# Seven products instead of eight for the second product of layer 2, in a tiled attention and two-layer MLP kernel

## The edit

Layer 2's second product is done by seven products too. For each group, h is made in four units of two pairs, and g stays on chip as blocks (`g_early`, `g_late`; the resident `w_out` of layer 1 no longer has a successor for layer 2). A fifth unit then multiplies: each of its seven products has four parts over the inner dimension (k) for each of two column blocks (a), six matmuls each. The products 1, 6, 7, 4 gather in one bank, 5 and 3 in another. For every product the operand of g is summed (`sum_g`), rounded (`round_g2`) and split (`lo_g2`) into `g_ring`, which has one place for each part. The sums of w_out are made in layer 1 beside those of w_in: 112 products are stored, and the ring loads one for every six matmuls of layer 2, 560 in all. The output is written transposed. The diff, cut:

```diff
+    UP = NPAIR // 2
+    UG = UP + 1
-    ORDER = [1, 4, 2, 5, 3, 7, 6]
-    SUMS = [1, 2, 5, 7, 6]
+    ORDER = [1, 2, 5, 6, 3, 7, 4]
+    MADE = [1, 2, 4, 5, 6, 3, 7]
+    SUMS = [5, 6, 3, 7]
-    WB = 10
-    NWQ = NPAIR * NM
-    NW = NQ * NWQ
+    WB = 18
+    NRAW = 2 * NPAIR
+    NWQ = NRAW * NM
+    def parts_of(u):
+        return 1 if u % UG < UP else UP
+    pieces = []
+    for u in range(NQ * UG + 1):
+        if u < NQ * UG:
+            pieces += [(u, 1, 0, a) for a in range(2)]
+        if u > 0:
+            pieces += [(u - 1, 4, k, a) for k in range(parts_of(u - 1)) for a in range(2)]
+        if u < NQ * UG:
+            pieces += [(u, 1, k, a) for k in range(1, parts_of(u)) for a in range(2)]
+            pieces += [(u, product, k, a) for product in ORDER[1:-1] for k in range(parts_of(u)) for a in range(2)]
+    place = {piece: m for m, piece in enumerate(pieces)}
+    NW = len(pieces)
...
+            g_ring = sb(ctx, "g_ring", [P, UP, 2, KH, TN], F32R)
+            g_late = sb(ctx, "g_late", [P, NPAIR // 2, 2, 2, TN])
...
+        def m_ps(u, product, a):
+            if product == 2:
+                bank = h2_ps[a]
+            elif product == 5 or product == 3:
+                bank = y_ps[a]
+            else:
+                bank = h2_ps[2 + a] if u % 2 == 0 else y_ps[2 + a]
+            return bank[:, 0:width(u // UG)]
...
+                    elif product == 6:
+                        pe.wait_ge(m_copied, 6 * u + COPIED[1] + a)
+                    elif product == 3:
+                        pe.wait_ge(m_copied, 6 * u + COPIED[5] + a)
+                    elif product == 7:
+                        pe.wait_ge(m_copied, 6 * u + COPIED[6] + a)
                     else:
-                        pe.wait_ge(m_added, pair * 8 + FREED[before])
+                        pe.wait_ge(m_added, 6 * u + ADDED[7] + a)
...
+            for u in range(NQ * UG):
+                product2(u, 1, range(1))
+                if u == 0:
+                    down1(NT1 - 1, FC - 2)
+                    down1(NT1 - 1, FC - 1)
+                else:
+                    product2(u - 1, 4, range(parts_of(u - 1)))
+                product2(u, 1, range(1, parts_of(u)))
+                for product in ORDER[1:-1]:
+                    product2(u, product, range(parts_of(u)))
+            product2(NQ * UG - 1, 4, range(UP))
...
+            def round_g2(q, i, k):
...
+                if i > 0:
+                    act.wait_ge(m_done, place[q * UG + UP, ORDER[i - 1], k, 1] + 1)
...
+                nc.scalar.copy(g_ring[:, k, 0, :, 0:width(q)], g_operand(q, i, k)).then_inc(gs_hi_ready, 1)
...
+            def lo_g2(q, i, k):
+                dve.wait_ge(gs_hi_ready, split_number(q, i, k) + 1)
+                n = width(q)
+                nc.vector.tensor_tensor(g_ring[:, k, 1, :, 0:n], g_operand(q, i, k), g_ring[:, k, 0, :, 0:n].bitcast(F32),
+                                        ALU.subtract).then_inc(gs_lo_ready, 1)
...
+            def down_unit(q):
+                u = q * UG + UP
+                finish_unit(u - 1)
+                for i in range(1, NM):
+                    product = ORDER[i]
+                    for k in range(UP):
+                        if product == 6 or product == 7 or product == 4:
+                            sum_g(q, product, k)
+                        if k == UP - 1 and (product == 5 or product == 7 or product == 4):
+                            add(u, ORDER[i - 1])
+                        lo_g2(q, i, k)
+                        if q + 1 < NQ and i == 2:
+                            sum_x(q + 1, k)
+                        elif q + 1 < NQ and i == 4:
+                            lo_x(q + 1, k)
+                if q + 1 < NQ:
+                    for i in range(UP, NM):
+                        lo_x(q + 1, i)
```

More of the change, by code:

```diff
@@ L71, in sb @@
             return ctx.enter_context(nc.sbuf_tensor(name, shape, dt))
+        with ExitStack() as ctx:
+            g_ring = sb(ctx, "g_ring", [P, UP, 2, KH, TN], F32R)
+            g_late = sb(ctx, "g_late", [P, NPAIR // 2, 2, 2, TN])
         w_out_hi = sb(whole, "w_out_hi", [P, FC, DM], F32R)
@@ L79, in mlp_attention_kernel @@
         with ExitStack() as ctx:
[L80 to L83, removed]
+            g_early = sb(ctx, "g_early", [P, NPAIR // 2, 2, 2, TN])
         up_hi = [sb(whole, f"up_hi{a}", [P, KC, FW], F32R) for a in range(2)]
@@ L121, in mlp_attention_kernel @@
             a2_lo.append(sb(whole, f"a2_lo{a}", [P, NR, S], F32R))
-        with ExitStack() as ctx:
-            t_h = sb(ctx, "t_h", [P, 2, TN])
         packed = sb(whole, "packed", [P, NR, 2, D])
         g_all1 = sb(whole, "g_all1", [P, 2, HT])
-        sb(whole, "t_h_end", [P, 2 * TN - NR * 2 * D - 2 * HT])
         with ExitStack() as ctx:
[L130 to L135, removed]
+            y_sb = sb(ctx, "y_sb", [P, 2, 2, 2, TN])
         with ExitStack() as ctx:
-            sb(ctx, "w_raw2_place", [P, KC, 2 * P])
+            sb(ctx, "w_raw_place", [P, KC, 2 * P])
             w_sum = sb(ctx, "w_sum", [P, NNEW, 2, KH, P])
-        g_hi = sb(whole, "g_hi", [P, 4, TN], F32R)
-        g_lo = sb(whole, "g_lo", [P, 4, TN], F32R)
-        y_sb = sb(whole, "y_sb", [P, KC, TN])
+        w_raw = sb(whole, "w_raw", [P, KC, 2 * P])
+        w_new = sb(whole, "w_new", [P, NNEW, 2, KH, P], F32R)
+        g_hi1 = sb(whole, "g_hi1", [P, 4, HT], F32R)
+        g_lo1 = sb(whole, "g_lo1", [P, 4, HT], F32R)
+        y_sb1 = sb(whole, "y_sb1", [P, KC, HT])
         with ExitStack() as ctx:
@@ L227, in halves, with is_up @@
             return t[:, :].rearrange("p (a c) -> p a c", a=2)
[L229 to L234, removed]
+        def is_up(u):
+            return u % UG < UP
         def width(q):
             return TN if q < NQ - 1 else TN // 2
[L240 to L261, removed]
@@ L263, in m_ps, with wait_product @@
-        def m_ps(q, p, product):
-            m = (q * NPAIR + p) * NM + ORDER.index(product)
-            return h2_ps[(m + 2) % 4][:, 0:width(q)]
+        def wait_product(engine, u, product, a):
+            engine.wait_ge(m_done, place[u, product, parts_of(u) - 1, a] + 1)
+        def m_ps(u, product, a):
[6 more added lines that the diff above has]
+            return bank[:, 0:width(u // UG)]
@@ new lines, in w_number, with g_pairs, c_block @@
+        def w_number(u, product, k, a):
+            raw = u % UG * 2 + a if is_up(u) else NPAIR + 2 * k + a
+            return raw * NM + MADE.index(product)
+        def g_pairs(first, n):
+            g = g_early if first < NPAIR // 2 else g_late
+            return g[:, first % (NPAIR // 2):first % (NPAIR // 2) + n]
+        def c_block(u, i, j, a):
+            q, s = u // UG, u % UG
+            if is_up(u):
+                return g_pairs(2 * s + a, 1)[:, 0, i - 1, j - 1, 0:width(q)]
+            return y_sb[:, a, i - 1, j - 1, 0:width(q)]
@@ new lines, in g_part, with part_number, part_source, split_number @@
+        def g_part(q, k, i, j):
+            return g_pairs(2 * k, 2)[:, :, i - 1, j - 1, 0:width(q)]
+        def part_number(u, e, a):
+            return 8 * (u // UG * UP + u % UG) + 2 * e + a
+        def part_source(u, e, a):
+            return m_ps(u, 4, a) if PARTS[e] == (2, 1) else c_block(u, *PARTS[e], a)
+        def split_number(q, i, k):
+            return UP * (NM * q + i) + k
+        def g_operand(q, i, k):
+            return g_part(q, k, *{1: (1, 1), 2: (2, 1), 5: (1, 2), 6: (1, 2), 3: (2, 2), 7: (1, 1), 4: (2, 1)}[ORDER[i]])
@@ L336, in load_w1_out @@
                 sp.dma_start(w1_raw_view(i), w_out_rows(w1_out, i)).then_inc(w1_ring[i % 2], 16)
[L338 to L343, removed]
             def make_w(b, first, end):
                 for m in range((b - 1) * WB + first, (b - 1) * WB + end):
-                    if m % NM == NM - 2 and m // NM + 1 < NPAIR:
-                        load_w2_in(m // NM + 1)
+                    if m % NM == NM - 2 and m // NM + 1 < NRAW:
+                        load_w_raw(m // NM + 1)
                     if 0 <= m < NWQ:
@@ L362, in load_w, with load_w_raw @@
                     sp.wait_ge(h_done, NT1 * FC)
[L363 to L367, removed]
+                wait_stored(sp, w_number(*pieces[m]))
+                sp.dma_start(w_ring[:, m % NSLOT].rearrange("p a k f -> p (a k f)").bitcast(F32),
+                             w_products[w_number(*pieces[m])]).then_inc(w_in[m % NSLOT], 16)
+            def load_w_raw(i):
                 if i >= 1:
                     sp.wait_ge(w_sum_ready, len(SUMS) * i)
-                    sp.wait_ge(w_lo_ready, NM * (i - 1) + ORDER.index(3) + 1)
-                sp.dma_start(w_raw2[:, :, :], w2_in.rearrange("(c p) f -> p c f", p=P)[:, :, i * 2 * P:(i + 1) * 2 * P]
-                             ).then_inc(w_raw_in, 16)
+                    sp.wait_ge(w_lo_ready, NM * (i - 1) + MADE.index(4) + 1)
+                if i < NPAIR:
```

(277 more changed lines are left out.)

219 lines of the change are left out of this document (45 added, 174 removed).

## What the kernel has to compute

```python
attn_out = attention(q, k, v, p)              # 8 x 8 heads x 576 x 64
x = attn_out.transpose(0, 2, 1, 3).reshape(4608, 512)
h = x @ moe_w_in                              # layer 1: 512 x 2048
x = (h * np.tanh(softplus(h))) @ moe_w_out    # 2048 x 512
h = x @ moe2_w_in                             # layer 2: 512 x 2048
out = (h - np.tanh(h)) @ moe2_w_out           # 2048 x 512
```

## Baseline

| | before |
|---|---|
| median of three runs | 1472.39 us |
| profiled execution's own time / its span | 1469.85 us / 1468.1 us |
| PE busy | 1440.2 us, 98% |
| VectorE / ScalarE / GpSimd busy | 752.0 / 680.6 / 76.3 us |
| chain that ended last, PE's share | 90% |
| moved by DMA | 201.66 MB, mean 137 GB/s |
| `w_ring` loads, `w_products` stores (256 KB each) | 280, 56 |

### One profiled run, no edit

How to read it: one execution, slowest core, us unless ns; L and a number is a source line. 1 busy time by engine, 2 the same in 40 slices (tenths; PEclk the granted TensorE clock), 3 DMA queues, 4 the chain that set the end, 5 groups by cost and what they waited for, 6 DMA issues and landing times.

```text
span 1468.1 us, 25028 instructions
## 1 busy us (share of the span) xinstructions
PE 1440.2 (98%) x9716; PEld 1259.3 (86%) x9716; DVE 752.0 (51%) x1278; ACT 680.6 (46%) x1308; POOL 76.3 (5%) x102
## 2 busy tenths in 40 slices
PE   5999999999999999999999999999999999999998
PEld 3899989999999889999988888888888888888897
DVE  5543353534435253345476665665566665665454
ACT  4656464555636456455543443333443434333333
POOL 0000021211112111000000000000000000000000
PEclk9999999999999999999999999999999999999999
DMA  7734455454454443231454414444153505432352
GB/s 262 290 136 134 151 178 158 151 157 158 153 180 163 139 149 118 78 117 46 162 170 122 150 53 136 123 123 137 51 158 122 177 11 154 122 124 89 112 191 93
DMA packets 143222, 201.66 MB, mean 137 GB/s; under 512 B 38400, under 2 KB 60672, under 8 KB 143104
## 3 DMA queue, kind: packets, MB, share of 16 engines
q1 hardware_dynamic: 143104, 200.06, 41.9%
HBM read 162.92 MB, written 37.09 MB: 136 GB/s over the span
## 4 chain that ended last, share of the span: by engine, by line
PE 90%; DMA 3%; ACT 2%; DVE 2%; SPq 1%; issue 1%; POOL 0%; ACTq 0%; DVEq 0%; POOLq 0%
PE y_ps L732 9%; PE y_ps L733 9%; PE y_ps L734 9%; PE y_ps L691 8%; PE y_ps L689 8%; PE y_ps L690 8%; PE h_ps L718 7%; PE h_ps L720 7%; PE h_ps L719 7%; PE h_ps L672 5%; PE h_ps L674 4%; PE h_ps L673 4%; PE at_ps L601 2%; DMA by_keys<-t 1%; PE at_ps L581 1%
## 5 line engine op out<-in xcount | busy, mean ns | idle before, releaser
L1142 DVE TENSOR_TENSOR g_lo<-g_all,g_hi 128x288 fp32r<-128x288 f32 x256 | 121.7, 475 | 361.0 <-ACT g_hi L865 359.9
L689 PE MATMUL y_ps<-g_hi,w_out_hi 128*128 128x288 f32 x1024 | 302.7, 296 | 0.0
L691 PE MATMUL y_ps<-g_hi,w_out_lo 128*128 128x288 f32 x1024 | 302.2, 295 | 0.0
L690 PE MATMUL y_ps<-g_lo,w_out_hi 128*128 128x288 f32 x1024 | 302.0, 295 | 0.0
L732 PE MATMUL y_ps<-w_out_hi,g_hi 128*128 128x512 f32 x576 | 224.5, 390 | 0.4 <-DVE g_lo L1178 0.4
L733 PE MATMUL y_ps<-w_out_hi,g_lo 128*128 128x512 f32 x576 | 224.3, 389 | 0.0
L734 PE MATMUL y_ps<-w_out_lo,g_hi 128*128 128x512 f32 x576 | 224.1, 389 | 0.0
L859 ACT ACTIVATE g_all<-h_ps 128x288 f32<-128x288 f32 x256 | 105.8, 413 | 242.8 <-PE h_ps L674 242.4
L718 PE MATMUL h_ps<-x_hi,w_ring 128*128 128x512 f32 (+1 forms) x560 | 206.0, 368 | 0.8 <-DVE g_right L1168 0.8
L720 PE MATMUL h_ps<-x_hi,w_ring 128*128 128x512 f32 (+1 forms) x560 | 206.0, 368 | 0.0
L719 PE MATMUL h_ps<-x_lo,w_ring 128*128 128x512 f32 (+1 forms) x560 | 206.0, 368 | 0.0
(11 more groups left out here) (104 smaller groups left out, 1858.5 us busy)
## 6 DMA issues: line engine op xcount, KB each, us to landing
w_ring<-w_products SPq DMA_DIRECT2D x280, 256.0 KB, 2.7
w_in_raw<-in_moe_w_in SPq DMA_DIRECT2D x32, 1024.0 KB, 5.2
w_products<-w_new SPq DMA_DIRECT2D x56, 256.0 KB, 2.2
v_nat<-in_v SPq DMA_DIRECT2D x16, 640.0 KB, 5.9
kT<-in_k SPq DMA_DIRECT2D x16, 576.0 KB, 4.5
qT<-in_q SPq DMA_DIRECT2D x16, 576.0 KB, 3.9
x_layer<-y_sb SPq DMA_DIRECT2D x64, 144.0 KB, 2.2
out_y<-y_sb SPq DMA_DIRECT2D x36, 256.0 KB, 2.6
```

Source lines behind the costliest of these rows:

```text
L689: nc.tensor.matmul(y_ps[j][:, 0:HT], w_out_hi[:, c, js], gh, start=c == 0, stop=False)
L690: nc.tensor.matmul(y_ps[j][:, 0:HT], w_out_hi[:, c, js], gl, start=False, stop=False)
L691: last = nc.tensor.matmul(y_ps[j][:, 0:HT], w_out_lo[:, c, js], gh, start=False, stop=c == FC - 1)
```

## Expected

The prediction took TensorE to bound layer 2, and weight loads its last group: -43.6 for matmuls, +9 for the last group, +4 for waits and layer 1 make -31, so 1441 us, 1430 to 1458 in 8 cases of 10.

## Timing with the edit

The kernel now needs 0.96% more time.

The median is 1486.72 us (1484.12 to 1489.17, four runs) against 1472.7 us before (a fourth run of that kernel included): a ratio of 1.0096, 95% interval 1.0075 to 1.0118. The kernel became 14 us slower where 1441 us was forecast. The profiled execution took 1489.17 us, its span is 1487.1 us.

What follows compares the result with a forecast made beforehand.

Steps and rivals of the forecast that it cites:

- 48 matmuls go from each of four full groups, 10.9 us each, 43.6 us.: Layer 2's second product: a full group issues 336 + 336 matmuls of 512 columns instead of 336 + 384, saving 43.6 us.
- VectorE has 61.5 us of work beside 76 us of matmuls, so it fits; 2 us for waits.: Layer 2's second product, per full group: VectorE's added operations fit beside the matmuls, tightly for products 6, 3, 7, 4; 2 us allowed.
- 2 us for layer 1.: Layer 1: twice as many weight sums share ScalarE with the first MLP; 2 us allowed.
- The last group is bound by its weight loads, 9 us longer.: Layer 2's last group: 29.4 MB of weights and 2.4 MB of output take about 93 us, against 83.9 now.
- The strongest way to slower, a queue that sustains only 171 GB/s.: Layer 2: at 171 GB/s, 147 MB of weights take 858 us, not 738; kernel near 1590 us; slower overall given 0.09.

## Afterwards

### Why the prediction was wrong

The main cause of the slowdown is the order of VectorE's work in layer 2's second product. Each of the seven products is worked off there in four parts over k, twelve matmuls a part, and for products 6, 7 and 4 VectorE first sums the part's g, ScalarE rounds the sum, and VectorE splits it. In the changed kernel these three run one after the other, and the next part's sum waits behind the split: 3.48 us a part where TensorE needs 2.72. Issuing each sum one part ahead, and nothing else, took the kernel from 1486.72 to 1438.35 us and turned a slowdown of 1% into a gain of 2.3%.

In the first full group TensorE lost 11.9 us in this way: 2.4 us while it waited for the splits of product 7, 6.6 us before product 4, and 2.8 us because its matmuls then ran at the lower clock. The 6.6 us have a second condition. VectorE's adds that free the banks for product 4 stand behind its four sums, and started at 893.88 us, 8.3 us after the last matmul of product 7 had ended. With the adds ahead of these sums product 4 could have begun at about 888 us, where the next group's twelve matmuls end that run in between (an estimate from the same rows). That order was not run, so how much it would have saved with the loop left as it is stays open.

Step by step:

- *48 matmuls go from each of four full groups, 10.9 us each, 43.6 us.* Right. With the sums ahead a full group takes 152.3 us against 163.2 us before, 10.9 us less. In the kernel as changed it took 164.0 us.
- *VectorE has 61.5 us of work beside 76 us of matmuls, so it fits; 2 us for waits.* This is the step that failed. The durations were right: the forecast's 1.22 us for an operation of 128x1024 is what the sums and splits take. The Trainium skill's "VectorE: DVE Perf Modes", in the section on the TRN2 errata, gives (N+151)/0.96 ns for an fp32 `tensor_tensor` add of N columns, an estimate of 1224 ns for 1024; the trace agrees, with means of 1220 ns for the sums and 1223 to 1225 ns for the splits. What failed was to add up busy time on one engine where the work is a loop over two. VectorE's own 2.28 us a part would have fitted into 2.72; the loop through ScalarE needs 3.48. Twelve parts of each group go through it (products 6, 7 and 4), and the adds that TensorE waits for stand in the same queue. The price was 48 us, not 2.
- *2 us for layer 1.* Too small. With the sums of w_out left out and nothing else changed the kernel took 1471.94 us, 14.8 us less. Busy time told nothing of it (ScalarE is busy for 345.7 of the 620 us from 100 to 720 us, 56%, and for 334.9 before the change). At the longest delay ScalarE stood 9.88 us at a rounding whose block had not arrived, the activation behind it came late, and TensorE stood 5.30 us. Without the sums TensorE's waits for this activation fall from 7.7 to 1.3 us. How the rest divides between late blocks, the additional rounding and GpSimd's work is open.
- *The last group is bound by its weight loads, 9 us longer.* Wrong in size. The forecast took the ceiling of the queue from shares below 1, about 323 to 339 GB/s; at these its 31.8 MB take 94 to 98 us, a little more than the 93 it worked with. In the last group of the changed kernel the share reached 1.00 and the queue moved 359 GB/s in one window of 25 us and 376 in the next; TensorE waited 0.7 us for weights. With the sums ahead the last group takes 83.4 us (94.3 from its first matmul to its last, less 10.9 of the group before that fall into it), before the change 85.0 (90.5 less 5.5). The Trainium skill's "HBM Reference", in Specifications (TRN2), puts a core that streams alone well above its share of about 358 GB/s; the trace agrees only in part, since its 359 and 376 GB/s lie at that share and 5% above it.
- *The strongest way to slower, a queue that sustains only 171 GB/s.* It did not happen: 171 GB/s was what the kernel before asked for, with the DMA engines busy for 0.53 of the window, and not what the queue gives.

With both losses taken away the kernel takes 1423.34 us, 49.1 us under the 1472.44 us of the kernel before; add back 48.4 for VectorE's order and 14.8 for layer 1, and 14.1 us of slowdown remain, where 14.0 were measured. Of the 49.1 us, the matmuls that went give 43.6 and the last group 1.6; the other 4 us are assigned to no step. The kernel of 1423.34 us leaves the sums of w_out out, which the change needs; with them, the best time measured is 1438.35 us. That this is close to the 1441 us forecast is partly luck, since a layer 1 dearer by 13 us stood against a last group cheaper by 11.

### What to carry to other kernels

When a buffer is refilled by work that passes from one engine to another and back, price the refill by the length of the loop (here 1.15 + 1.06 + 1.22 us and the hand-overs), not by the busy time of either engine, and hold that against the time in which the consumer empties it. If the loop is longer, the first remedy costs no work: issue the next part's first step before this part's last. And before a queue that is served in order is given additional work, ask what stands behind that work when its input is late.

### What the runs showed of the hardware

- A wait of 6.43 us of TensorE cost more than itself: the granted clock of the 5.7 us after it was 0.50, the lower level of 1.2 GHz, and matmuls of 512 columns started 0.43 us apart instead of 0.227, 2.7 us more. With the sums ahead there was no such wait, and the granted clock of that stretch stayed at 1.00. The Trainium skill's "TensorE: Matmul & The Clock Gate", Part 1, tells of two levels, 1.2 and 2.4 GHz; the granted clocks of 0.50 and 1.00 agree.
- Two VectorE operations of 1.22 us, the second not waiting for the first's result, start 1.14 us apart, so shown durations overlap a little.
- In the last group of the changed kernel, where nearly all that DMA moves are blocks of 256 KB, it moved 357 to 376 GB/s in windows of 25 us with the DMA share at 1.00 or slightly over, above the 339 GB/s that scaling a share of 0.70 had suggested.
